# Moving the turning of the next rows behind the second half's turns in a mixture-of-experts block

### What does this kernel compute?

```python
for e in range(E):
    mask = expert_idx == e
    xe = x[mask]
    h = np.maximum(xe @ w1[e], 0.0)
    ye = h @ w2[e]
    out[mask] = gate_w[mask, None] * ye
```

### What was edited?

In each block the turning of the next rows moves from ahead of the down projections to a place behind the turns of h's second half. Two chunks of down projections, where there was one, now run ahead of both.

```diff
--- before.py
+++ after.py
@@ -1706,12 +1706,12 @@
                 up(par, 1, range(KC // 2))
                 turn_h(g, 0)
                 up(par, 1, range(KC // 2, KC)).then_inc(h_done, 1)
-                turn_block(g + 2)
                 pe.wait_ge(ht_ready, g * 2 + 1)
                 pe.wait_ge(w_ready, ep * (2 * CHUNKS) + (par * CHUNKS + CHUNKS - 2))
-                down(par, range(1))
+                down(par, range(2))
                 turn_h(g, 1)
-                down(par, range(1, FC // 2))
+                turn_block(g + 2)
+                down(par, range(2, FC // 2))
                 pe.wait_ge(ht_ready, g * 2 + 2)
                 pe.wait_ge(w_ready, ep * (2 * CHUNKS) + (par * CHUNKS + CHUNKS))
                 down(par, range(FC // 2, FC)).then_inc(y_done, 1)
```

### What does the profiler show before the change?

One profiled execution on the slowest core, in us unless ns is written; L12 is line 12 of the kernel. 1 busy time (PEld: TensorE's weight loads), 2 busy tenths in 40 slices (PEclk: granted clock), 3 DMA queues, 4 the chain that ended last, 5 costly groups with the idle time before them and its releaser, 6 DMA issues. The chain is left out here.

```text
span 806.0 us, 12023 instructions
## 1 busy us (share of the span) xinstructions
PE 788.9 (98%) x4080; PEld 642.3 (80%) x4081; DVE 566.9 (70%) x1058; ACT 340.3 (42%) x510; POOL 402.4 (50%) x299
## 2 busy tenths in 40 slices
PE   8999999999999998999999999999999999999997
PEld 7677777776777767888888888789998998998995
DVE  6676667667676677445454454589988898898885
ACT  4343344334343432234443332265644545554552
POOL 3563456556660004889998777364223223322423
PEclk9999999999999998999999999999999999999999
DMA  6433433333511023878887668350000000100101
GB/s 169 116 94 99 135 86 105 85 105 96 133 43 29 20 105 94 278 233 274 255 259 253 218 205 257 101 199 2 0 1 27 14 2 0 40 1 1 41 0 40
DMA packets 51568, 84.94 MB, mean 105 GB/s; under 512 B 17088, under 2 KB 23232, under 8 KB 51520
## 3 DMA queue, kind: packets, MB, share of 16 engines
q1 hardware_dynamic: 33184, 37.20, 16.0%
q10 hardware_dynamic: 15856, 39.00, 15.6%
q0 software_dynamic: 2480, 8.13, 2.9%
HBM read 60.51 MB, written 10.49 MB: 88 GB/s over the span
## 5 line engine op out<-in xcount | busy, mean ns | idle before, releaser
L631 POOL TENSOR_TENSOR w_lo<-stage,w_hi 128x1024 fp32r<-128x1024 f32 x71 | 169.1, 2409 | 61.0 <-ACT w_hi L828 30.6
L693 POOL TENSOR_TENSOR g_lo<-t_g,g_hi 128x384 fp32r<-128x384 f32 x64 | 68.6, 1072 | 180.0 <-ACT g_hi L867 180.0
L1389 PE MATMUL ps_o<-probs,v 128*65 128x384 f32 x384 | 139.9, 486 | 0.0
L828 ACT CAST w_hi<-stage 128x1024 fp32r<-128x1024 f32 x70 | 73.1, 1050 | 145.5 <-POOL w_lo L631 61.7
L757 ACT ACTIVATE probs<-ps_s 128x768 f32<-128x768 f32 x96 | 77.8, 811 | 121.1 <-PE ps_s L1378 121.1
L976 DVE TENSOR_REDUCE row_max<-ps_w 128x1 f32<-128x768 f32 x92 | 87.6, 954 | 42.5 <-PE ps_w L1450 42.1
L1755 PE MATMUL ps_in<-x_hi,w_hi 128*128 128x384 f32 x256 | 84.5, 338 | 1.3 <-DVE x_hi L1320 0.8
L1755 PE MATMUL ps_in<-x_lo,w_hi 128*128 128x384 f32 x256 | 84.5, 338 | 0.1
L1755 PE MATMUL ps_in<-x_hi,w_lo 128*128 128x384 f32 x256 | 84.4, 337 | 0.0
L1389 PEld LDWEIGHTS ps_o<-probs,v 128*65 128x65 f32 x384 | 50.2, 137 | 38.7 <-issue 35.8
L1771 PE MATMUL ps_acc<-w_hi,g_hi 128*128 128x512 f32 x186 | 74.7, 402 | 2.4 <-ACT g_hi L867 1.5
(11 more groups left out here) (257 smaller groups left out, 1647.5 us busy)
## 6 DMA issues: line engine op xcount, KB each, us to landing
stage<-in_moe_w_dram ACTq DMA_DIRECT2D x56, 512.0 KB, 4.1
zkq<-in_kq_dram SPq DMA_DIRECT2D x16, 384.0 KB, 3.4
q<-k SPq DMA_DIRECT2D x30, 192.0 KB, 3.4
x_in<-xb SPq DMA_DIRECT2D x17, 256.0 KB, 4.5
y_rows<-y_sb SPq DMA_DIRECT2D x16, 256.5 KB, 4.5
stage<-in_moe_w_dram SPq DMA_DIRECT2D x8, 512.0 KB, 4.6
stage<-in_moe_w_in_dram ACTq DMA_DIRECT2D x8, 512.0 KB, 4.2
stage<-in_moe_w_out_dram ACTq DMA_DIRECT2D x8, 512.0 KB, 4.5
```

The lines of the kernel that those rows point to most:

```text
L631: nc.gpsimd.tensor_tensor(w_lo[par][:, c, :], stage[:, c % STAGES, :], w_hi[par][:, c, :].bitcast(F32), ALU.subtract).then_inc(w_ready, 1)
L693: nc.gpsimd.tensor_tensor(g_lo[s % GATES][:], t_g[:], g_hi[s % GATES][:].bitcast(F32), ALU.subtract).then_inc(g_ready, 1)
L828: nc.scalar.copy(w_hi[par][:, c, :], stage[:, c % STAGES, :]).then_inc(w_hi_done, 1)
L1389: ins = nc.tensor.matmul(ps_o[0:D + 1, a, 0:HALF], v1[h % 3][:, j, 0:D + 1], probs[j % 2][:, a * HALF:(a + 1) * HALF], start=(j == 0), sto ...
```

### What were the times without the change?

| what | value |
|---|---|
| median of 3 runs | 807.14 us (805.47 to 808.53) |
| time of the profiled execution | 807.74 us |
| its span | 806.0 us |
| TensorE busy | 788.9 us, 98% of the span |
| VectorE busy | 566.9 us, 70% |
| ScalarE busy | 340.3 us, 42% |
| GpSimd busy | 402.4 us, 50% |
| turns of x_in (L1661) | 64, four a block in 16 blocks, the first at 328.5 us and the last at 515.2 us |

### What happened to the run time?

Slower: a run takes 1.1% more time than it did.

The changed kernel takes 816.45 us (median of 6 runs, 815.5 to 817.91) against 807.82 us of the kernel before (6 runs, 805.47 to 809.19). The ratio is 1.0113, with a 95% interval of 1.0099 to 1.0127: 8.6 us slower.

The account below looks back on a forecast made before the run. TensorE was taken to bound the kernel; 0.51 us of waiting plus 0.1 for a weight load minus 0.06 for relu made 0.55 us a block, times 16 = 9 us, from 807.1 to 816.0 us, range 811.5 to 819.5.

Parts of the forecast that it names:

- TensorE bounds the stage: Expert blocks: TensorE is busy for all 40.00 us at full clock, so a gap in a block is paid in full, 16 times.
- The wait ahead of the first down projection: Between up and down projections: TensorE waits 0.51 us for VectorE's low part of half 0, including some 0.06 us signal passing.
- a weight load that is no longer hidden: At the first down projection: the weight load behind the wait adds about 0.1 us a block.
- The moved turns of x_in: Four turns take 0.58 us in the old place and about as much behind the turns of h.
- The wait of half 1's turn for relu: Ahead of the turn of h's second half: this small wait goes, saving at most 0.06 us a block.
- The margin of half 1's split: Ahead of the chunk needing the second half: the margin from 406.52 to 406.76 shrinks to some 0.1 us, but holds.
- The split of the next rows: At the end of each block: it still ends over 1 us ahead of the next block.
- Later permission for ScalarE's overwriting: Later x_turned lets ScalarE start on the next weights some 2.4 us later; counted as nothing, but stretches the range upward.
- The sum: Per block: 0.51 + 0.1 - 0.06 = 0.55 us, times 16 = 9 us, from 807.1 to 816 us.
- The strongest way to the other side: First down projection: split in time in most blocks or load ahead of the wait; 1 us saved, 806 us; no separate chance.

### Why was the prediction right?

Predicted were 816.0 us (811.5 to 819.5) and slower with a chance of 0.88; measured were 816.45 us against 807.82 us.

The main cause, as forecast: TensorE waits in every one of 16 blocks for VectorE to finish the low part of h's first half. In a block that took 12.30 us the turns of x_in (the next block's rows) had filled that time but for an estimated 0.01 to 0.03 us; moved away, they left 0.59 us of waiting and were paid again behind the first chunks, and the block takes 12.81 us. It is shown from two sides. With the six matmuls of the first two chunks reordered so that those which need only the high part run first, and all turns left where the change put them, the block takes 12.32 us and the kernel 808.86 us. With four transposes of the identity added in the slot instead, 9.4 us of work in all, the kernel takes 816.26 us, no more than without them.

Point by point:

- TensorE bounds the stage, so a gap is paid in full. Right: 7.3 us more over 15 blocks, 0.49 us each, against 0.52 us read inside one block.
- The wait ahead of the first down projection: 0.51 us were read, and 0.1 us added for a weight load that is no longer hidden. The slot measured 0.59 us, but made otherwise: 0.46 us until VectorE was done and 0.13 us from there to the load, where the signal had been put at 0.06 us. In the first three blocks it did take 0.05 us, as from the end of relu to the turn that waits for it; in the other 13 it took 0.12 us, with a step of register work for a second wait in between. No load time came on top in the spacing of the loads: the second one followed 0.11 us after the first (407.69, 407.80), as it does behind a turn (403.67, 403.78 before). The weight load did wait, though it reads the high part, ready since 406.84 us. The Trainium skill, "TensorE: Matmul & The Clock Gate", section "Step-by-step: what each phase is for", says that TensorE can pull weight loads ahead of matmuls in flight. In running streams this trace agrees: each load starts about 0.23 us ahead of its matmul. Behind this wait it shows no such pull.
- The moved turns of x_in were taken to cost about what they had cost, 0.58 us. They cost 0.46 us: the two groups of turns side by side take 0.99 us where the one took 0.53 us. This term was mis-sized by 0.12 us a block.
- The wait of half 1's turn for relu was put at no more than 0.06 us of gain. It was 0.03 us: in the kernel before that turn's load came at 404.27, and by the spacing of 0.23 us was due at 404.24.
- The margin of half 1's split was said to shrink to some 0.1 us but hold. This step failed. The low part ended at 411.24 us, 0.03 us after the fifth chunk's load was due (411.21), and the load came at 411.36. It cost little, 0.05 us over the 24 down matmuls, since a load runs some 0.23 us ahead of its matmul and most of the delay fell into that lead (the matmuls started at 411.21, 411.43 and 411.70, hardly off their spacing). The slot is real, though: with two chunks, and the turns of x_in back in their old place, the same slot holds 0.63 us of idle time and the kernel takes 814.8 us. The split of the next rows did end in time, at 412.56 us, 1.45 us ahead of the next block.
- Later permission for ScalarE's overwriting was forecast at 2.4 us and counted as nothing. The delay was 2.3 us (in the last block the first overwrite comes 9.0 us after the block's start, 526.40 against 517.36, and 6.8 us in the kernel before, 515.57 against 508.81), and TensorE does not pay for it in the expert blocks: with the high parts first that stage is as long as before, 188.18 us against 188.24 us, with the turn as late. But at the start of the dense layer a wait of 0.5 us became one of 1.5 us, which counting nothing had left out; that the late overwrites cause it is read from the order of ScalarE's work and not shown by a run of its own.

The sum came out at 0.55 us a block against 0.52 us measured inside one: 8.8 us and 8.3 us over 16 blocks, where the medians differ by 8.6 us. Part of the closeness is that terms offset each other: the turns cost less than counted, the second gap and the dense layer's start more.

The strongest way to the other side, that the split comes in time or the load goes ahead of the wait, did not occur in any of the 16 blocks.

### What carries over to other kernels?

Work that waits for nothing may be what hides another engine's latency: before moving it, look at which signal the instruction behind it waits for, and when that signal comes. Here one piece of work, the turns of the next rows, filled a slot of 0.6 us. Moving it alone, with one chunk of down projections still ahead of both turns, cost 6.6 us (814.07 us against 807.49 us before). Leaving it and only putting a second chunk ahead of the turns of h's second half opened another slot of the same length ahead of the fifth chunk and cost 7.3 us (814.8 us). If a slot can't be filled, reorder the work behind the wait so that what needs the late half of a result comes last: running the four matmuls of the high part ahead of the two of the low part gave the whole stage back (188.18 us against 188.24 us) without moving anything else.

### What did the runs show of the hardware?

- From the end of a VectorE operation to the weight load that waited for it took 0.05 us from relu to the turn in all 16 blocks of the kernel before, and 0.05 us from the split's low part to the down projection in the first three blocks of the changed kernel (343.14 to 343.20), but 0.12 us in its other 13 (407.56 to 407.69, 411.24 to 411.36). In those 13 the number for a second wait, for the weights, is worked out from a loop's register, and the record of that step (32 ns, at 407.60) lies between VectorE's end and the load; in the first three it is a constant and no such step is there. Working the number out ahead of the wait for the split might save up to 0.07 us in each of 13 blocks, 0.9 us in all; that is an estimate from these distances, and no run tried it.
- Eight transposes of 128x128 in one row take 0.97 to 1.00 us by the starts of weight loads around them, four take 0.53 to 0.59 us.
- In all 16 blocks the wait ahead of the first down matmul held its weight load too, though what the load reads had been ready for 0.85 us (406.84 to 407.69 in the block read).
